# Fused attention and two feed-forward layers on one core: one subtraction moved from VectorE to GpSimd, and three pieces of work reordered

## What was changed

1. The low half of the activations of steps 0 to 12 (`low1`, one 128x512 subtraction each) is done by GpSimd and no longer by VectorE. It signals a semaphore of its own, `g1_early`; the steps from 13 on stay on VectorE and signal `g1_ready`. `wait_g1` picks the one that applies.
2. On ScalarE, the high half of a weight piece that belongs to step 14 or later is made at the end of the step before it, and no longer inside the step, behind `evac1`. For earlier steps this was so already.
3. On VectorE, `column_norms` of the last two weight matrices (at steps 4 and 8), which waits for a run of matmuls, comes behind `rational` and no longer ahead of it.

```diff
         def wait_g1(engine, n):
-            engine.wait_ge(g1_ready, n + 1)
+            if n < LATE - 1:
+                engine.wait_ge(g1_early, n + 1)
+            else:
+                engine.wait_ge(g1_ready, n + 2 - LATE)
...
         def _(pool):
...
+            def low1(n):
+                pool.wait_ge(g1_high, n + 1)
+                pool.tensor_tensor(g1[n % 2][1], d1[n % 2], g1[n % 2][0], ALU.subtract).then_inc(g1_early, 1)
+
             for s in range(FIRST, FIRST + UNITS):
+                if 1 <= s < LATE:
+                    low1(s - 1)
...
         def _(act):                        # s >= LATE
...
                     if s < STEPS:
                         evac1(s)
-                    for w, n in splits_at(s):
-                        piece_high(w, n)
                     if u < UNITS:
                         exponent()
...
-                for w, n in splits_at(s + 1) if s + 1 < LATE else ():
+                for w, n in splits_at(s + 1):
                     piece_high(w, n)
...
         def _(dve):                        # s < LATE
...
-                    if s >= 1:
-                        low1(s - 1)
                     if s >= 0:
                         polynomial(s)
...
-                    for n in tops_at(s):
-                        if n >= 4:
-                            column_norms(n)
                     if s >= 0:
                         rational(s)
                     for n in tops_at(s):
                         if n >= 4:
+                            column_norms(n)
                             top_scales(n)
```

More of the change, by code:

```diff
@@ L311, in build @@
         g1_high, g1_used = sem("g1_high"), sem("g1_used")
-        g1_ready = sem("g1_ready")
+        g1_early, g1_ready = sem("g1_early"), sem("g1_ready")
         y_act, y_dve = sem("y_act"), sem("y_dve")
```

## The computation

```python
scores = where(mask, scale * q @ k.T - slope * abs(rel), -1e9)   # mask: 0 <= rel < 128
x = softmax(scores) @ v                       # 2304 tokens x 512
h = x @ w_in                                  # first layer
P = a[0] + a[1]*h + a[2]*h**2 + a[3]*h**3
Q = 1.0 + abs(b[0])*abs(h) + abs(b[1])*h**2
x2 = (P / (Q + 1e-6)) @ w_out
h = x2 @ w_in2                                # second layer
out = where(h > 0, h, exp(min(h, 0)) - 1) @ w_out2
```

## Baseline

| | before |
|---|---|
| median of 3 runs | 924.38 us (923.56 to 927.02) |
| the profiled execution | 927.02 us, span 925.2 us |
| TensorE matmul busy (PE) | 886.7 us, 96% |
| VectorE busy (DVE) | 674.0 us, 73% |
| ScalarE busy (ACT) | 577.3 us, 62% |
| GpSimd busy (POOL) | 82.0 us, 9% |
| chain that ended last | PE 81%, DVE 9%, issue 3%, ACT 2%, DMA 2% |

### One profiled run, no edit

One profiled execution on the slowest core, in us unless ns is written; L12 is line 12 of the kernel. 1 busy time (PEld: TensorE's weight loads), 2 busy tenths in 40 slices (PEclk: granted clock), 3 DMA queues, 4 the chain that ended last, 5 costly groups with the idle time before them and its releaser, 6 DMA issues.

```text
span 925.2 us, 19468 instructions
## 1 busy us (share of the span) xinstructions
PE 886.7 (96%) x7420; PEld 679.2 (73%) x7420; DVE 674.0 (73%) x1466; ACT 577.3 (62%) x1127; POOL 82.0 (9%) x101
## 2 busy tenths in 40 slices
PE   6698998799999999999999999999999999999997
PEld 4486886577777777777777777777777777777664
DVE  5679889989796778777867787778677766664332
ACT  3689889777665566566655665666555655553442
POOL 1501110001010101010101010101010000000000
PEclk9899999999999999999999999999999999999999
DMA  9983440243223222323232323232314100000001
GB/s 256 279 262 125 117 125 16 76 131 115 63 75 93 57 73 58 91 58 72 59 93 58 72 59 91 58 72 59 88 46 84 46 24 1 4 12 12 1 24 23
DMA packets 159917, 72.39 MB, mean 78 GB/s; under 512 B 93840, under 2 KB 149712, under 8 KB 159824
## 3 DMA queue, kind: packets, MB, share of 16 engines
q1 hardware_dynamic: 159536, 71.14, 28.8%
q10 hardware_dynamic: 288, 0.00, 0.0%
HBM read 53.48 MB, written 17.57 MB: 77 GB/s over the span
## 4 chain that ended last, share of the span: by engine, by line
PE 81%; DVE 9%; issue 3%; ACT 2%; DMA 2%; SPq 1%; POOL 1%; DVEq 0%; ACTq 0%; POOLq 0%
PE psum L810 19%; PE psum L812 18%; PE psum L811 18%; PE psum L908 6%; PE psum L910 6%; PE psum L909 6%; PE psum L787 3%; PE psum L738 3%; DVE w_lo L1333 2%; DVE temps L1377 1%; DVE temps L1384 1%; DMA temps<-moe_w_in 1%; ACT temps L1063 1%; SPq L410 1%; DVE score L1263 1%
## 5 line engine op out<-in xcount | busy, mean ns | idle before, releaser
L810 PE MATMUL psum<-late,w_hi 128*128 128x256 f16 x576 | 157.6, 274 | 3.9 <-issue 3.2
L810 PE MATMUL psum<-g,w_hi 128*128 128x256 f16 x576 | 157.6, 274 | 3.3 <-issue 2.2
L810 PE MATMUL psum<-x_hi,w_hi 128*128 128x256 f16 x576 | 158.7, 275 | 0.3 <-DVE w_lo L1333 0.3
L811 PE MATMUL psum<-x_lo,w_hi 128*128 128x256 f16 x576 | 158.1, 274 | 0.0
L812 PE MATMUL psum<-x_hi,w_lo 128*128 128x256 f16 x576 | 158.0, 274 | 0.0
L812 PE MATMUL psum<-g,w_lo 128*128 128x256 f16 x576 | 157.6, 274 | 0.0
L811 PE MATMUL psum<-g,w_hi 128*128 128x256 f16 x576 | 157.6, 274 | 0.0
L811 PE MATMUL psum<-late,w_hi 128*128 128x256 f16 x576 | 157.6, 274 | 0.0
L812 PE MATMUL psum<-late,w_lo 128*128 128x256 f16 x576 | 157.6, 274 | 0.0
L1377 DVE SCALAR_TENSOR_TENSOR temps<-temps,small 128x512 f32<-128x512 f32 x72 | 54.9, 762 | 89.0 <-ACT temps L1063 89.0
L1079 ACT ACTIVATE g<-temps 128x512 f16<-128x512 f32 x72 | 45.4, 630 | 109.0 <-DVE temps L1400 88.0
(11 more groups left out here) (152 smaller groups left out, 1789.2 us busy)
## 6 DMA issues: line engine op xcount, KB each, us to landing
prob_rows<-prob SPq DMA_DIRECT2D x49, 256.0 KB, 2.0
late<-moe_w_in SPq DMA_DIRECT2D x13, 512.0 KB, 5.7
temps<-prob_rows SPq DMA_DIRECT2D x100, 64.0 KB
probT<-prob_rows SPq DMA_DIRECT2D x96, 64.0 KB
v_in<-v SPq DMA_DIRECT2D x19, 256.0 KB, 4.8
out<-final SPq DMA_DIRECT2D x16, 256.0 KB, 2.1
late<-moe_w_out SPq DMA_DIRECT2D x7, 512.0 KB, 6.1
w_hi<-moe_w_out SPq DMA_DIRECT2D x6, 512.0 KB, 6.6
```

The source lines that it names most:

```text
L810: pe.matmul(out_ap, ws[0], ms[0], start=first, stop=False, skip_group_check=True)
L811: pe.matmul(out_ap, ws[0], ms[1], start=False, stop=False, skip_group_check=True)
```

## On the chip

The edit cost 0.59% of the run time.

The changed kernel takes 930.05 us (median of 6 runs, 929.66 to 931.26), against 924.54 us for the kernel before (median of 6 runs). The ratio is 1.0059, with a 95% interval of 1.0045 to 1.0074: 5.5 us slower, where 4.9 us faster was forecast. The profiled execution took 930.27 us, with a span of 928.4 us.

A forecast was written before the change was run, and what follows sets the result against it. The prediction took VectorE to set the pace before 190 us and TensorE, busy without a gap, from there on. Its sum was 924.4 - 5.4 + 1 - 0.5 = 919.5 us, range 914.5 to 924.5 us.

The forecast's parts named there:

- the moved subtraction's 0.60 us: VectorE's path before 190 us: moving `low1` to GpSimd saves 0.60 us in 9 of 13 steps, 5.4 us.
- The prediction's duration for GpSimd, 0.97 us: GpSimd takes about 0.97 us for an operation of this size; its result, wanted a step later, isn't waited for.
- Its count: The subtraction is on the path in 9 of 13 steps; those around 92 to 112 us run at TensorE's pace.
- free capacity: GpSimd is idle from 130 to 160 us, so it can take the moved subtraction.
- would only fill a wait for TensorE: Later column norms, in a stretch where TensorE is the limit, only fill a wait: nothing gained or lost.
- The strongest way to the slower side: ScalarE stands 1 to 3 us for reloaded weights in about five steps, TensorE waits; some 930 us, slower 0.08.
- reaches the end nearly one to one: What TensorE gains before 190 us reaches the end one to one, as it is busy without a gap afterwards.
- The long wait of TensorE at step 14: The wait of 3.16 us at 174.70 us moves earlier, and stays.
- whether ScalarE would have capped the gain (+1 us): ScalarE, busy 28.18 of 30 us between 130 and 160 us, limits the gain: 1 us taken off.
- the clock won back (-0.5 us): A shorter wait of TensorE loses less of its clock, 0.94 from 160 to 190 us: about 0.5 us back.

## Review

### Why the prediction was wrong

**The main cause: VectorE and GpSimd stand still for each other.** The kernel became 5.5 us slower (930.05 against 924.54 us), where 4.9 us faster was forecast. The prediction took the moved subtraction's 0.60 us off the path nine times, 5.4 us, and asked only whether GpSimd's result would come in time. It did come in time: no view has a wait for it. But while GpSimd subtracts 128x512 elements from SBUF, a VectorE operation with two inputs in SBUF stands still for 0.97 us: the product in `polynomial` went from 0.61 to 1.58 us, 0.97 us more, for the 0.60 us that were saved. That is a loss of 0.37 us a time; with the later column norms undone, ten of the 13 steps took 0.29 to 0.37 us more each and step 5 only 0.07 us more, since a wait for TensorE ahead of it got 0.30 us shorter. Only steps 7 and 13 took less. In step 7 the standstill was 0.48 us and a wait for ScalarE of the same length went away; in step 13 GpSimd's subtraction met a VectorE operation with an input in PSUM, nothing stood still, and the whole 0.60 us of the forecast was gained. In sum, with only this one of the costly parts left, steps 0 to 14 took 2.37 us more and the kernel 1.4 us more (926.2 against 924.8 us). The term of the sum was -5.4 us and measured +2.4 us. The prediction's duration for GpSimd, 0.97 us, was that of another operation; this one takes 1.16 us alone, and that the standstill is 0.97 us too is chance. Its count was off as well: it put the steps around 92 to 112 us at TensorE's pace, and two of those three took 0.31 and 0.36 us more.

That it is the standstill, and not a wait for GpSimd's result, was shown by giving the old kernel a GpSimd subtraction that nobody used: 11.0 us more. With half the elements it was 4.8 us, with fills that read nothing no more than before. The Trainium skill says so in "SBUF — State Buffer", section "SBUF: two separate sides": GpSimd shares a port pair with VectorE, as an exclusive lock held for the whole instruction, and a VectorE operation with two SBUF inputs competes for it against a GpSimd operation that reads SBUF. The runs agree: with the unused subtraction, `low1` (two SBUF inputs) went from 0.68 to 1.31 us in the mean, an operation with one input in PSUM kept its 0.69 us beside it, and fills did no harm. In size the standstill is 0.2 us less than GpSimd's operation takes alone (0.97 of 1.16 us, 1.08 of 1.27 us, 0.53 of 0.73 us).

The trace of the kernel before shows the standstill itself, further back, where GpSimd scales queries (128x512) beside the product in `polynomial`:

```profile
259.64 1.24 POOL L646 TENSOR_TENSOR q_in<-q_in,small 128x512 f32<-128x512 f32 x1 [8.46 <-DMA k_in<-k]
```

```profile
259.90 1.53 DVE L1384 TENSOR_TENSOR temps<-temps 128x512 f32<-128x512 f32 x1
```

The product takes 0.69 us elsewhere and 1.53 us here. Most of VectorE's path in steps 1 to 13 is made of operations with two SBUF inputs (`denominator`, `low1`, the weights' low halves, the product, `rational`), and in the kernel before GpSimd has no operation of this size in them, and none at all between 130 and 160 us. The prediction read that as free capacity.

**The second cause: the column norms were not free.** Against the forecast it is the smaller part (0 forecast, +2.4 us measured), but of the loss itself it is as large as the first: 2.37 us each in steps 0 to 14. The prediction held that the later norms, in steps 4 and 8, would only fill a wait for TensorE. In step 4 of the kernel before, VectorE took them up at 94.51 us and was at no time idle around them; there was no wait to fill. Step 8 shows both sides. In the kernel before, VectorE's norms and TensorE's matmul behind them:

```profile
126.89 0.28 DVE L1340 TENSOR_REDUCE small<-psum 128x1 f32<-128x128 f32 x1
```

```profile
127.43 0.39 PE L692 MATMUL psum<-ident,small 128*128 128x128 f32 x2
```

and in the changed kernel:

```profile
130.30 0.28 DVE L1347 TENSOR_REDUCE small<-psum 128x1 f32<-128x128 f32 x1
```

```profile
130.63 0.49 PE L701 MATMUL psum<-ident,small 128*128 128x128 f32 x2 [2.10 <-DVE small L1347]
```

The norms now start behind three operations of `rational` (0.61 + 0.70 + 0.75 us on the chain), and TensorE, whose program has the spreading matmul at this place, stands 2.10 us for them (1.3 us in step 4). Behind it in TensorE's order are the next step's matmuls, which VectorE in turn stands for: 2.55 us idle before the next scores, 1.22 us in the kernel before. With the subtraction put back on VectorE and this order kept, the kernel took 928.2 us against 924.8 us, 3.4 us more, 2.37 us of it in steps 0 to 14. The term of the sum was 0.

**The reload was no cause.** The strongest way to the slower side was said to be ScalarE's wait for the reloaded weights at the end of a step, with a time of 930 us. The time came out so, the reason is another. The waits are there, 0.98 and 1.00 us in the changed kernel, but with this part alone the kernel took 924.55 us against 924.8 us. The prediction feared 1 to 3 us in each of about five steps; it was 1 us in two, and TensorE waited for neither.

**What held.** What steps 0 to 13 lose or gain reaches the end nearly one to one: in the profiled executions the changed kernel is 1.87 us ahead at step 0, 3.05 us behind at step 14, 3.21 us at step 23 and 3.20 us at step 71. The long wait of TensorE at step 14 moves along, later and not earlier, and gets shorter (3.16 us before, 2.56 us after). The two small terms of the sum were not put to the test: whether ScalarE would have capped the gain (+1 us), since there was no gain, and the clock won back (-0.5 us); the mean granted clock between 160 and 190 us fell from 0.94 to 0.89.

### What to carry to other kernels

Before work goes from VectorE to GpSimd, look at what VectorE runs meanwhile. If its operations have two inputs in SBUF and GpSimd's reads SBUF, the move saves VectorE the operation's own length (0.60 us) and costs it a standstill nearly as long as GpSimd's operation (0.97 of 1.16 us), and this shows as no wait: compare mean durations of the same operation before and after. An operation "that only fills a wait" needs a row which shows that wait on its own engine; and whoever is behind it in another engine's fixed order (here the spreading matmul, 2.10 us) counts as much as the operation itself.

### What the runs showed of the hardware

The wait at step 14 has a tail whose length differs between runs of nearly the same schedule. In most of them TensorE stands still there for about 3 us and then runs at the lower of its two clock levels (1.2 and 2.4 GHz) for a while. The stretch 175 to 185 us of the kernel before, then of the changed kernel with the subtraction put back on VectorE (length; busy time and instructions of TensorE's matmuls, its weight loads, VectorE, ScalarE, GpSimd; granted clock; DMA share; GB/s):

```profile
175.00:185.00 10.00, 7.14 (x54) 5.89 (x55) 9.44 (x22) 7.12 (x14) 1.04 (x1) 0.83 0.25 66
```

```profile
175.00:185.00 10.00, 6.83 (x37) 4.69 (x36) 9.49 (x21) 6.54 (x13) 1.02 (x1) 0.66 0.30 82
```

The mean granted clock is 0.83 in the one and 0.66 in the other, with the same wait of 3.2 us ahead of it. The kernels with 0.66 (this one, and the kernel before with unused GpSimd fills added) are the two that took 1.4 to 1.5 us more than the kernel before from step 14 to step 71. With the column norms put back, the low clock fell into the ten microseconds ahead of the wait (0.83 from 165 to 175 us, 1.00 from 175 to 185 us), and that run took 1.19 us less than the kernel before from step 14 on. So differences of 1 to 1.5 us between single profiled executions say nothing about a change here. What sets the length and the place of the tail was not settled.
